# Reordering three spots on ScalarE and VectorE beside the second group's attention

## The diff under test

Three places are reordered; no instruction is added or taken away but one wait. In the second pair VectorE copies down tile 0 of the first pair out ahead of the half sum of block product 1, and that copy now waits itself for GpSimd's first half sum of block product 5, which reads what it overwrites. ScalarE does the last rounding of the second pair after the step's copies of products and its square, in the third pair. On VectorE, in each later pair of layer 1, the second addition stands ahead of the attention's sums of squares of the same step; only the fourth pair (`pp` 3) has such sums there.

```diff
@@ ScalarE, second_pair
                 g_round(1, 3)
                 sigmoid(1, 2)
-                g_round(1, 2)
@@ ScalarE
             def layer1(pp):
                 u, at = prods_of(pp)[0], STEPS * pp
                 attend(at)
+                if pp == 2:
+                    g_round(1, 2)
                 part(u, 0)
@@ VectorE, second_pair
+                dve.wait_ge(*x_summed(0, 5, 0))
+                flush(0, 0)
                 half_sum(1)
-                flush(0, 0)
                 last_sum()
@@ VectorE, layer1
                 norm(at + 5)
+                add(u, 1, halves(held[:, 2, :]))
                 attend(at + 5)
-                add(u, 1, halves(held[:, 2, :]))
                 flush(9, 10)
```

## What the kernel has to compute

```python
kv  = einsum('bhsd,bhse->bhde', k, v)          # batch 4, heads 8, seq 576, head_dim 64
out = einsum('bhsd,bhde->bhse', q, kv)
out = out / sqrt(mean(out * out, -1) + 1e-6) * g_norm
x   = out.transpose(0, 2, 1, 3).reshape(2304, 512)
h   = x @ w_in                                 # 512 -> 2048
x   = (h * sigmoid(h)) @ w_out                 # 2048 -> 512
out = ((x @ w_a) * (x @ w_b)) @ w_out2         # 512 -> 1536 -> 512
```

## The kernel as it stood

| what | value |
|---|---|
| median of 3 runs | 864.48 us (864.33 to 864.65) |
| profiled execution, its own time | 863.48 us |
| its span | 861.5 us |
| PE busy | 852.5 us (99%) |
| DVE busy | 512.7 us (60%) |
| ACT busy | 279.7 us (32%) |
| POOL busy | 607.9 us (71%) |
| chain of waits, PE's share | 96% |
| a rounding on ACT (L1232) from PSUM, mean of 86 | 643 ns |
| VectorE's half sum of block product 2 (L1435), at 58.84 us | 0.75 us |
| the reduction (L1393) at 133.85 us; DVE idle before it, for ACT's square | 0.56 us; 1.13 us |
| granted TensorE clock | 9 (tenths, 90% or more) in all 40 slices |

### One profiled run, no edit

The page is one execution under the profiler, slowest core; times in us unless marked ns, Lnnn a source line. Parts: engine busy times, 40 slices in busy tenths (PEclk is TensorE's granted clock), DMA queues, the critical chain, the costliest instruction groups (busy, mean ns, idle before and its releaser), DMA issues.

```text
span 861.5 us, 16439 instructions
## 1 busy us (share of the span) xinstructions
PE 852.5 (99%) x6374; PEld 815.1 (95%) x6374; DVE 512.7 (60%) x778; ACT 279.7 (32%) x469; POOL 607.9 (71%) x881
## 2 busy tenths in 40 slices
PE   8999999999999999999999999999999999999998
PEld 7899999999999999999999999999999999999997
DVE  4766755767885666666855445265395552554536
ACT  3774534534532223233522112121252121211220
POOL 1756655566778777766778788797899786877770
PEclk9999999999999999999999999999999999999999
DMA  9754141111102011011102111111011421210104
GB/s 291 195 136 108 49 107 52 26 50 50 50 25 75 25 49 50 27 48 51 49 25 73 39 38 49 49 51 50 25 50 49 133 76 33 67 49 25 50 25 110
DMA packets 47003, 55.58 MB, mean 65 GB/s; under 512 B 11728, under 2 KB 32464, under 8 KB 46928
## 3 DMA queue, kind: packets, MB, share of 16 engines
q1 hardware_dynamic: 44192, 49.55, 20.1%
q10 hardware_dynamic: 2736, 4.98, 1.8%
HBM read 49.81 MB, written 4.72 MB: 63 GB/s over the span
## 4 chain that ended last, share of the span: by engine, by line
PE 96%; DMA 1%; DVE 1%; issue 0%; ACT 0%; ACTq 0%; POOL 0%
PE ps L828 49%; PE ps L914 8%; PE ps L915 8%; PE ps L916 8%; PE ps L936 6%; PE ps L938 6%; PE ps L937 6%; PE ps L845 3%; DMA kvq<-in_q_dram 1%; PE ps L797 1%; PE ps L751 1%; PE ps L735 1%; PE ps L765 1%; PE ps L785 1%; DVE stat L1393 0%
## 5 line engine op out<-in xcount | busy, mean ns | idle before, releaser
L828 PE MATMUL ps<-x_hi,w_hi 128*128 128x288 f32 x1064 | 228.4, 296 | 0.4 <-DVE held L1489 0.3
L828 PE MATMUL ps<-x_lo,w_hi 128*128 128x288 f32 x1064 | 228.3, 296 | 0.0
L828 PE MATMUL ps<-x_hi,w_lo 128*128 128x288 f32 x1064 | 227.0, 295 | 0.0
L828 PEld LDWEIGHTS ps<-x_hi,w_hi 128*128 128x128 f32 x1064 | 180.1, 188 | 9.6 <-issue 1.1
L828 PEld LDWEIGHTS ps<-x_hi,w_lo 128*128 128x128 f32 x1064 | 171.8, 189 | 0.0
L828 PEld LDWEIGHTS ps<-x_lo,w_hi 128*128 128x128 f32 x1064 | 170.0, 188 | 0.0
L1207 ACT COPY kept<-ps 128x576 f32<-128x576 f32 x114 | 73.3, 643 | 289.1 <-PE ps L828 289.1
L541 POOL TENSOR_SCALAR w_hi<-wt 128x256 fp32r<-128x256 f32 x152 | 70.2, 462 | 110.1 <-PE ps L828 103.1
L1535 DVE TENSOR_TENSOR xy<-xy,ps 128x384 f32<-128x384 f32 (+1 forms) x188 | 94.0, 510 | 85.6 <-PE ps L916 84.9
L914 PE MATMUL ps<-g_hi,d_hi 128*128 128x384 f32 x384 | 128.9, 336 | 0.3 <-ACT o_sb L1106 0.3
L915 PE MATMUL ps<-g_lo,d_hi 128*128 128x384 f32 x384 | 128.9, 336 | 0.0
(11 more groups left out here) (114 smaller groups left out, 1230.5 us busy)
## 6 DMA issues: line engine op xcount, KB each, us to landing
raw<-in_moe_w_out_dram SPq DMA_DIRECT2D x28, 512.0 KB, 3.7
raw<-in_moe_w_in_dram SPq DMA_DIRECT2D x15, 512.0 KB, 3.5
raw<-in_moe_w_a_dram SPq DMA_DIRECT2D x12, 512.0 KB, 3.6
raw<-in_moe_w_b_dram SPq DMA_DIRECT2D x12, 512.0 KB, 3.5
kvq<-in_k_dram SPq DMA_DIRECT2D x8, 576.0 KB, 5.2
out_dram<-xy SPq DMA_DIRECT2D x26, 128.0 KB, 2.4
kvq<-in_v_dram ACTq DMA_DIRECT2D x4, 576.0 KB, 12.0
kvq<-in_v_dram SPq DMA_DIRECT2D x4, 576.0 KB, 7.2
```

The costliest lines, as they stand in the source:

```text
L828: mm = pe.matmul(ps[:, bank + s, 0:PART], w, x[:, n, c, s * PART:(s + 1) * PART], start=(begins and first), stop=last, skip_group_check=no ...
```

## On the chip

The kernel needs nearly the same time, 0.25% less.

| | before | after |
|---|---|---|
| median | 864.58 us (863.69 to 865.14, 12 runs) | 862.25 us (861.73 to 863.16, 12 runs) |
| ratio of the two | | 0.9975, 95% interval 0.9967 to 0.9982 |
| span of the profiled execution | 861.5 us | 859.9 us |
| PE busy | 852.5 us | 852.1 us |

The kernel is 0.25% faster: 2.33 us by the medians, 1.6 to 2.9 us by the interval.

A forecast was written before the change was run, and what follows sets the result against it. The prediction took TensorE to bound the kernel, busy 852.5 of 861.5 us. Three shortened waits, 1.1 + 0.5 + 0.45 = 2.05 us off 864.48, gave 862.4 us, range 861.9 to 863.3.

The forecast's parts named there:

- The bound: Whole kernel: TensorE is busy 852.5 of 861.5 us, so only its idle stretches can be won; the change touches three.
- The copy ahead of the half sum: Second pair, VectorE: down tile's copy ends at 55.78 instead of 56.90, winning 1.12 us of TensorE's 1.19 us wait.
- The sum then waits for GpSimd: Second pair, VectorE: the half sum, moved behind the copy, waits for GpSimd, but nothing needs it soon; no size given.
- The copies ahead of the rounding: Third pair, ScalarE: products' copy no longer behind a 0.64 us rounding; 0.77 us between matmuls becomes 0.27, about 0.50 back.
- The addition ahead of the sums of squares: Layer 1, VectorE: addition no longer behind a 0.56 us reduction; 0.30 us wait plus 0.15 lost overlap, about 0.45 us.
- The sum: All three places: 1.1 + 0.5 + 0.45 = 2.05 us off 864.48, or 862.4 us.
- The strongest way to the other side: Copy stretched beside GpSimd's sum, TensorE waiting similarly for a later flush or delayed low part: near 864.3; within 0.2% 0.25.

## Review

### Why the prediction was right

The main cause of the gain is that TensorE no longer stands waiting at three places where it needed a result that stood behind other work in the queue of VectorE or ScalarE. The waits were 1.19, 0.35 and 0.30 us. Between the two traces 1.12, 0.59 and 0.56 us were won there and almost nothing was given back: 2.27 us behind the third place and 2.20 at the last matmul, beside the 2.33 us that the medians fell, from 864.58 to 862.25 us (ratio 0.9975, 0.9967 to 0.9982).

- **The bound.** The prediction said that TensorE bounds the kernel and only its idle time can be won. Behind the first 36 us the traces show no wait of TensorE but those at the three places, and none after the change. Each place reordered by itself removed its own wait and left the others. With the copy alone TensorE still waited 0.34 and 0.32 us later on and the kernel took 863.55 us against 864.40 (ratio 0.9984 to 1.0001); with the other two places alone it took 863.70 (0.9981 to 0.9999). By time alone neither half is far from the noise; the traces tell them apart.
- **The copy ahead of the half sum: 1.12 us forecast.** Right in size: from the last up matmul to the second head pair's products it was 1.63 us before and 0.51 after. It did not take quite the whole wait: the products still start 0.14 us behind the copy's end, as before, and the same pair of instructions is 0.35 us apart elsewhere. Of the 1.12 us, about 0.44 is time in which VectorE's half sum was held by GpSimd's (1.19 us beside it, 0.75 alone). The prediction took the 1.19 us as the trace had it and named the stretching beside GpSimd only as a danger to the copy. How long the hold is depends on when GpSimd's sum starts: in the trace of the changed kernel with only the copy put back behind the half sum, GpSimd's sum began about 0.4 us later against VectorE's work and the half sum took 1.57 us. So 1.12 us is the worth in executions like the one traced, and that the others were like it is not shown.
- **"The sum then waits for GpSimd."** This side step of the prediction was wrong. The GpSimd sum that VectorE's half sum waits for had ended almost 5 us earlier (50.29 against 55.23). What lengthened the half sum was running beside another GpSimd sum, which it needs nothing from; a half sum that waits for nothing of GpSimd's took 1.20 us in the same place. Once moved, the half sum started 0.11 us before that GpSimd sum's record ended (56.28 and 56.39) and took 0.75 us, as the copy fills the time before. The forecast of the time did not rest on this step.
- **The copies ahead of the rounding: 0.50 us forecast.** 0.59 was won. The prediction counted the lost overlap of the first matmul after a wait (0.77 us against 0.27) but not the second one's: in the trace of before that follows after 0.25 us where 0.17 is usual, 0.08 more.
- **The addition ahead of the sums of squares: 0.45 us forecast.** 0.56 was won: 0.47 at the wait (0.64 us against 0.17), as forecast, and again 0.08 at the next matmul. The addition ran early, as said, and the reduction still waited for its square.
- **The sum: 2.05 us forecast, 2.27 by the traces.** The terms of the second and third place were mis-sized by about 0.1 each, for one reason, the second matmul after a wait.
- **The strongest way to the other side.** It had the copy stretched beside GpSimd's sum as the half sum was, and new waits behind. The copy, which reads PSUM, took 0.55 us beside GpSimd's sum, as everywhere else. The rounded tile, moved behind the products' copies, was in time.

The absolute time of 862.4 us lay close to the measured 862.25. Part of that closeness is luck: the 2.05 us fell 0.2 short of the traces, and the start of the kernel, up to the first plain products, moved by up to 1.3 us between single traces of the same code.

### What to carry to other kernels

Where the bounding engine is 99% busy, list its few waits, and for each look at what stood ahead of the releasing instruction in its own engine's queue; if the one in front has slack, exchange them. Cost a wait by the start-to-start distance of the bounding engine's instructions against the same pair elsewhere, over the next two instructions, not by the idle column: waits shown as 0.35 and 0.30 us were worth 0.59 and 0.56, and one shown as 1.19 was worth 1.12 and left a rest that the column does not show. A long record of an instruction may be a hold and not work; compare it with the same instruction elsewhere before deciding what to put in front. Before a semaphore is blamed for it, look up when the signal that the code waits for was given.

### What the runs showed of the hardware

A VectorE sum of two SBUF tiles (128x576, float32) took 0.75 us alone. Beside a GpSimd sum on SBUF that had started first it took 1.19 to 1.21 us in four traces, in one of them for VectorE's other half sum, and 1.57 us in the one where GpSimd's began later. It started in the record at once and ended 0.61 or 0.62 us after GpSimd's record, though no semaphore tied them. The hold is thus booked as busy time of VectorE and shows in no column of waits. The same is seen in another VectorE operation with two SBUF inputs, 0.75 us alone, in the trace of before. It ended at 74.28, which is 0.62 us after the GpSimd operation's 73.66:

```profile
72.92 0.74 POOL L561 TENSOR_TENSOR wt<-raw,wt 128x256 f32<-128x256 f32 x1
...
73.13 1.15 DVE L1449 TENSOR_TENSOR x_lo<-x_sums,x_hi 128x576 fp32r<-128x576 f32 x1
```

A VectorE copy out of PSUM and a reduction of one SBUF tile ran beside the same kind of GpSimd sum in 0.55 and 0.54 us, their usual durations.

The Trainium skill, in "SBUF — State Buffer", section "SBUF: two separate sides", says that a VectorE operation with two SBUF inputs and a GpSimd operation that reads SBUF share a port pair under an exclusive lock, and that "the other fully blocks". The trace agrees in which operations were held: 1.20 us beside GpSimd against 0.75. It differs a little in the length, as the held sum ended 0.61 us behind GpSimd's record and not the whole 0.75.

Behind the two short waits of TensorE (0.35 and 0.30 us) the first matmul lost about 0.15 us of the usual overlap (0.77 - 0.27 - 0.35 and 0.64 - 0.17 - 0.30) and the second 0.08, at a granted clock of 1.0 in the profiled execution.
